# An fp32r attention and two-MLP kernel: the first MLP's down-product with tokens as weights, y turned by VectorE

## What was changed

`down` now has 128 tokens of g standing in the array and the 512 columns of w_out's chunk moving: three groups of 128 tokens, so three banks `acc[0..2]` with tokens on partitions and 512 features in the free dimension. The freed bank `acc[3]` serves `up` as the second of its two banks. y must be turned for the second MLP: VectorE empties each of the three banks with `nc.vector.transpose`, which turns every 32x32 square in its place, and the stores to DRAM put the squares where they belong: 16 stores a tile in runs of 32 values (128 bytes), four to each of the first four unit loads' places in SyncE's queue. ScalarE has no part in y any more. `y_dram` changes its layout, and reads of it have runs of 128 values. `down` waits for each bank by itself. The diff, without the declarations, the renamed calls and the reads of y:

```diff
@@ -65,6 +65,9 @@
 
 PAIRS = HEADS // 2
 HALF = TOK // 2
+GROUPS = TOK // P
+QUADS = P // CHUNK
+Y_STORES = 16 * QUADS * QUADS
 V_SLOTS = 4
 
 
@@ -137,7 +140,7 @@
         g_neg = at("g_neg", GR + 1536, [P, TOK])
         g_hi = at("g_hi", GR + 3072, [P, 2, TOK], F32R)
         g_lo = at("g_lo", GR + 6144, [P, 2, TOK], F32R)
-        y_stage = at("y_stage", YS, [P, KT, TOK])
+        y_stage = at("y_stage", YS, [P, GROUPS, MODEL])
         al = at("al", YS + 6144, [P, CH1])
 
         w_raw_more = y_stage.rearrange("p a b -> p (a b)").rearrange("p (i c) -> p i c", i=W_MORE)
@@ -310,11 +312,9 @@
 
             return acc[(2 * g + half) % 3]
 
-        def up_bank(first_tile, j):
-
-            if first_tile:
-                return h_ps if j else acc[3]
-            return pt_ps if j % 2 else h_ps
+        def up_bank(j):
+
+            return acc[3] if j % 2 else h_ps
 
         def score_parts(b):
 
@@ -542,42 +542,51 @@
 
                     if n + W_STAGE + W_MORE < W1_UNITS:
                         load_w(n + W_STAGE + W_MORE)
-            def store_y(t):
-                sp.wait_ge(y_act_done, t + 1)
-                sp.wait_ge(y_dve_done, t + 1)
-                sp.dma_start(y_dram[:, :, bass.ds(t * TOK, TOK)], y_stage[:, :, :]).then_inc(y_stored, 16)
+            def store_y(t, q):
+
+                rows = y_stage[CHUNK * q:CHUNK * (q + 1)].rearrange("p g (k m b) -> p m g k b", m=QUADS, b=CHUNK)
+                for m in range(QUADS):
+                    sp.dma_start(y_dram[CHUNK * m:CHUNK * (m + 1), bass.ds(t * GROUPS, GROUPS), :,
+                                        CHUNK * q:CHUNK * (q + 1)], rows[:, m]).then_inc(y_stored, 16)
 
             with sp.Fori(1, TILES - 2) as t:
-                store_y(t - 1)
+                sp.wait_ge(y_turned, t * GROUPS)
                 for c in range(HEADS):
+                    if c < QUADS:
+                        store_y(t - 1, c)
                     load_unit((t + 1) * HEADS + (c + 4), c % 2)
-            store_y(TILES - 3)
+            sp.wait_ge(y_turned, (TILES - 2) * GROUPS)
             for c in range(HEADS - 4):
+                store_y(TILES - 3, c)
                 load_unit((TILES - 1) * HEADS + c + 4, c % 2)
 
             def y_part(s, q, h):
 
-                return y_dram.rearrange("p (h q) n -> p h q n", h=2)[:, h:h + 1, q, s * TOK2:(s + 1) * TOK2]
+                return y_dram[:, s * TOK2 // P:(s + 1) * TOK2 // P, 2 * h + q, :]
+
+            def y_rows(y_in):
+
+                return y_in.rearrange("p t (g n) -> p (t g) n", n=P)
 
             def load_y_first():
-                sp.wait_ge(y_stored, 16 * 3)
+                sp.wait_ge(y_stored, Y_STORES * 3)
                 sp.wait_ge(up_done, (TILES - 1) * CH1)
                 sp.wait_ge(w_lo_done, W1_UNITS)
                 for h in range(2):
-                    sp.dma_start(y_in0[:, 2 * h:2 * h + 2].rearrange("p (h t) c -> p h (t c)", h=1), y_part(0, 0, h))\
+                    sp.dma_start(y_rows(y_in0[:, 2 * h:2 * h + 2]), y_part(0, 0, h))\
                         .then_inc(y_first[0], 16)
                 for h, y_in1 in enumerate((y_in1a, y_in1b)):
-                    sp.dma_start(y_in1.rearrange("p (h t) c -> p h (t c)", h=1), y_part(0, 1, h))\
+                    sp.dma_start(y_rows(y_in1), y_part(0, 1, h))\
                         .then_inc(y_first[1], 16)
 
             def load_y(s, q):
                 if q == 0:
-                    sp.wait_ge(y_stored, 16 * TILES)
+                    sp.wait_ge(y_stored, Y_STORES * TILES)
                     sp.wait_ge(ws_lo_done, PRODUCTS * PAIRS2 * s)
                 else:
                     sp.wait_ge(yc_lo_done, PRODUCTS * (2 * (s - 1) + 1))
                 for h in range(2):
-                    sp.dma_start(wr[:, 2 * h:2 * h + 2].rearrange("p (h t) c -> p h (t c)", h=1), y_part(s, q, h))\
+                    sp.dma_start(y_rows(wr[:, 2 * h:2 * h + 2]), y_part(s, q, h))\
                         .then_inc(y_loaded, 16)
 
             def load_ab(n):
@@ -632,6 +641,9 @@
 
             sp.wait_ge(x_lo_done, UNITS)
             load_y_first()
+            sp.wait_ge(y_turned, (TILES - 1) * GROUPS)
+            for q in range(QUADS):
+                store_y(TILES - 2, q)
             load_ab(0)
             for s in range(SUPERS):
                 first = s * PAIRS2
@@ -640,6 +652,9 @@
                         load_ab(n)
                     if n == 1:
                         load_wo()
+                        sp.wait_ge(y_turned, TILES * GROUPS)
+                        for q in range(QUADS):
+                            store_y(TILES - 1, q)
                         load_wo_last()
                     if 2 <= n <= PAIRS2:
                         for item in wo_items(n - 2):
@@ -929,12 +944,10 @@
             def up(t, j, x_at, first_tile, values=None, steps=range(KT)):
 
                 n = t * CH1 + j
-                h = up_bank(first_tile, j)
-                if not first_tile:
+                h = up_bank(j)
+                if not first_tile or j >= 2:
 
                     pe.wait_ge(g_done, n - 1)
-                elif j >= 2:
-                    pe.wait_ge(g_done, n)
                 if first_tile:
                     pe.wait_ge(w_lo_done, 2 * j + 1)
                 w = slot(2 * j)
@@ -957,14 +970,12 @@
                 pe.wait_ge(g_lo_done, n + 1)
                 if first_tile:
                     pe.wait_ge(w_lo_done, 2 * j + 2)
-                elif j == 0:
-
-                    pe.wait_ge(y_act_done, t)
-                    pe.wait_ge(y_dve_done, t)
                 w = slot(2 * j + 1)
-                for f in range(KT):
-                    c = slice(f * P, (f + 1) * P)
-                    last = three(acc[f][:, 0:TOK], w[:, 0, c], w[:, 1, c], g_hi[:, j % 2], g_lo[:, j % 2],
+                for i in range(GROUPS):
+                    if j == 0 and not first_tile:
+                        pe.wait_ge(y_turned, t * GROUPS - (GROUPS - 1 - i))
+                    m = slice(i * P, (i + 1) * P)
+                    last = three(acc[i][:, :], g_hi[:, j % 2, m], g_lo[:, j % 2, m], w[:, 0], w[:, 1],
                                  j == 0, j == CH1 - 1)
                 last.then_inc(down_done, 1)
 
@@ -1029,7 +1040,6 @@
             mix_early(PAIRS - 1, 0)
             mix_early(PAIRS - 1, 1)
             tile(0, 2)
-            pe.wait_ge(g_done, CH1)
             with pe.Fori(1, TILES - 2) as t:
                 tile(t, 2)
             tile(TILES - 2, 1)
@@ -1075,7 +1085,7 @@
                     elif n:
                         pe.wait_ge(c21_done, 2 * (n - 1) + mat + 1)
                     else:
-                        pe.wait_ge(y_act_done, TILES)
+                        pe.wait_ge(y_turned, TILES * GROUPS)
                 elif k == K_M5:
                     bank_of = y_ps[mat]
                     pe.wait_ge(u2_copied, 2 * n + mat + 1)
@@ -1108,7 +1118,7 @@
                     if s:
                         pe.wait_ge(o_dve_done, 4 * s)
                     else:
-                        pe.wait_ge(y_dve_done, TILES)
+                        pe.wait_ge(y_turned, TILES * GROUPS)
                 else:
                     pe.wait_ge(z_added, 2 * s + 2)
 
@@ -1147,7 +1157,7 @@
                         for mat in range(2):
                             if n == 0 and k == K_M1:
                                 if mat:
-                                    pe.wait_ge(g_done, TILES * CH1)
+                                    pe.wait_ge(g_done, TILES * CH1 - 1)
                                 open_bank(y_ps[mat], mat)
                             product(n, k, mat)
                         if n == 0 and k == K_M1:
@@ -1247,19 +1257,6 @@
                 if not first_tile or j >= 2:
                     act.wait_ge(down_done, n - 1)
                 nc.scalar.activation(g_hi[:, j % 2], g_raw[:, :], ACT.Copy).then_inc(g_hi_done, 1)
-
-            def empty_y(t):
-
-                act.wait_ge(down_done, (t + 1) * CH1)
-                if not isinstance(t, int) or t >= 1:
-                    act.wait_ge(y_stored, t * 16)
-                nc.scalar.activation(y_stage[:, 0], acc[0][:, 0:TOK], ACT.Copy)
-                nc.scalar.activation(y_stage[:, 1], acc[1][:, 0:TOK], ACT.Copy).then_inc(y_act_done, 1)
-
-            def store_y(t):
-                act.wait_ge(y_act_done, t + 1)
-                act.wait_ge(y_dve_done, t + 1)
-                act.dma_start(y_dram[:, :, t * TOK:(t + 1) * TOK], y_stage[:, :, :]).then_inc(y_stored, 16)
 
             def tile(t, attention):
                 first = isinstance(t, int) and t == 0
@@ -1300,8 +1297,6 @@
                         hi_unit(u + 3, c + 3, 1)
                         weights(3)
                         continue
-                    if c == 0 and not first:
-                        empty_y(t - 1)
                     if attention == 2 or c < HEADS - 1:
                         exps(u + 1, (c + 1) % 2, prob, prob)
```

(26 more changed lines are left out.)

## The computation

```python
x = attention(q, k, v, mem_k, mem_v)                    # 3072 x 512; chunks of 32 queries see 8 + 16 + 32 + 8 keys
h = x @ moe_w_in                                        # 3072 x 2048
g = np.maximum(h, 0.0) + moe_alpha * np.minimum(h, 0.0)
y = g @ moe_w_out                                       # 3072 x 512, the product that is changed
out = ((y @ moe2_w_a) * (y @ moe2_w_b)) @ moe2_w_out    # 3072 x 1536, back to 3072 x 512
```

## Where the time went without the edit

| | before |
|---|---|
| median of 3 executions | 1134.12 us (1134.08 to 1136.12) |
| the profiled execution | 1134.74 us, span 1132.9 us |
| PE busy | 1126.9 us, 99% |
| weight loads (PEld) | 1028.7 us, 91%, 188 ns for one of 128x128 |
| VectorE, ScalarE, GpSimd busy | 868.5 us (77%), 643.2 us (57%), 427.5 us (38%) |
| granted PE clock | 1.00 throughout |
| chain that ended last | PE 94%, POOL 3% |
| VectorE f32 operation of 128 elements (L1555), of 512 (L1853) | 283 ns, 686 ns |
| DMA queue q1 | 34528 packets, 128.14 MB, 33.2% of 16 engines' span |
| a unit load of attention, 576 KB | 3.7 us from issue to landing |

### One profiled run, no edit

The page is one execution under the profiler, slowest core; times in us unless marked ns, Lnnn a source line. Parts: engine busy times, 40 slices in busy tenths (PEclk is TensorE's granted clock), DMA queues, the critical chain, the costliest instruction groups (busy, mean ns, idle before and its releaser), DMA issues.

```text
span 1132.9 us, 18870 instructions
## 1 busy us (share of the span) xinstructions
PE 1126.9 (99%) x6006; PEld 1028.7 (91%) x6007; DVE 868.5 (77%) x2090; ACT 643.2 (57%) x1502; POOL 427.5 (38%) x405
## 2 busy tenths in 40 slices
PE   9999999999999999999999999999999999999998
PEld 7999999999999999999999888888888888888887
DVE  6888888888888888888444798997666897666675
ACT  7876656566666565655344555565445565444453
POOL 6997777777777776775244000000000000000000
PEclk9999999999999999999999999999999999999999
DMA  8353212112121121220212645578211178211054
GB/s 293 120 182 107 84 64 91 63 62 91 63 91 62 63 91 62 81 82 12 104 38 71 227 149 213 205 252 284 77 53 59 38 247 273 94 40 73 1 192 162
DMA packets 35800, 130.72 MB, mean 115 GB/s; under 512 B 3472, under 2 KB 7952, under 8 KB 33424
## 3 DMA queue, kind: packets, MB, share of 16 engines
q1 hardware_dynamic: 34528, 128.14, 33.2%
q10 hardware_dynamic: 1200, 1.70, 0.4%
HBM read 106.24 MB, written 23.59 MB: 115 GB/s over the span
## 4 chain that ended last, share of the span: by engine, by line
PE 94%; POOL 3%; DMA 1%; DVE 1%; issue 1%; ACT 1%; SPq 0%; DVEq 0%; POOLq 0%; ACTq 0%
PE bank L833 15%; PE bank L835 15%; PE bank L834 15%; PE bank L839 10%; PE bank L840 10%; PE bank L841 10%; PE pair_ps L839 5%; PE pair_ps L840 5%; PE pair_ps L841 5%; PE pair_ps L853 2%; PE pair_ps L924 2%; POOL w_first L730 1%; POOL kq L715 0%; DMA y_stage<-w 0%; DMA pairs_early<-pairs 0%
## 5 line engine op out<-in xcount | busy, mean ns | idle before, releaser
L774 POOL TENSOR_TENSOR g_lo<-g_raw,g_hi 128x384 fp32r<-128x384 f32 x96 | 97.5, 1016 | 78.8 <-ACT g_hi L1249 78.8
L840 PE MATMUL bank<-yc,ws 128*128 128x512 f32 x324 | 126.0, 389 | 0.0
L839 PE MATMUL bank<-yc,ws 128*128 128x512 f32 x324 | 126.0, 389 | 0.0
L841 PE MATMUL bank<-yc,ws 128*128 128x512 f32 x324 | 126.0, 389 | 0.0
L1249 ACT ACTIVATE g_hi<-g_raw 128x384 fp32r<-128x384 f32 x128 | 67.3, 526 | 92.2 <-DVE g_raw L1625 88.9
L1581 DVE STREAM_TRANSPOSE pt_turned<-prob 32x128 f32<-32x128 f32 x384 | 115.5, 301 | 4.6
L1211 ACT ACTIVATE prob<-prob,neg_max 96x128 f32<-96x128 f32 x220 | 85.7, 391 | 45.4 <-DVE neg_max L1555 45.2
L1625 DVE SCALAR_TENSOR_TENSOR g_raw<-g_neg,al,bank 128x384 f32<-128x384 f32 x128 | 78.7, 614 | 42.6 <-ACT g_neg L1241 39.6
L1241 ACT ACTIVATE g_neg<-bank 128x384 f32<-128x384 f32 x128 | 62.9, 491 | 81.0 <-PE bank L835 80.5
L1419 ACT ACTIVATE p_split<-p_all 128x512 fp32r<-128x512 f32 x126 | 77.2, 630 | 53.1 <-PE bank L841 39.3
L1601 DVE TENSOR_REDUCE x_raw<-pair_ps 64x384 f32<-64x768 f32 x56 | 53.2, 950 | 60.7 <-PE pair_ps L924 60.6
(11 more groups left out here) (197 smaller groups left out, 3227.6 us busy)
## 6 DMA issues: line engine op xcount, KB each, us to landing
wo_parts<-wo_dram SPq DMA_DIRECT2D x42, 768.0 KB, 4.8
u_raw<-units SPq DMA_DIRECT2D x53, 576.0 KB, 3.7
wr<-w_ab SPq DMA_DIRECT2D x18, 1024.0 KB, 5.1
wo_dram<-wo_stage SPq DMA_DIRECT2D x14, 768.0 KB, 8.7
y_dram<-y_stage SPq DMA_DIRECT2D x6, 768.0 KB, 4.2
out<-o_stage SPq DMA_DIRECT2D x9, 512.0 KB, 4.7
y_stage<-w SPq DMA_DIRECT2D x16, 256.0 KB, 2.9
wr<-y_dram SPq DMA_DIRECT2D x8, 512.0 KB, 5.6
```

Source lines behind the costliest of these rows:

```text
L774: nc.gpsimd.tensor_tensor(g_lo[:, j % 2], g_raw[:, :], g_hi[:, j % 2].bitcast(F32), ALU.subtract)\
L839: nc.tensor.matmul(out_ap, w_hi, m_hi, start=first, stop=False, skip_group_check=True)
L840: nc.tensor.matmul(out_ap, w_hi, m_lo, start=False, stop=False, skip_group_check=True)
L841: return nc.tensor.matmul(out_ap, w_lo, m_hi, start=False, stop=True, skip_group_check=True)
```

## Measured

Change in run time: +0.17%.

The changed kernel takes 1136.78 us in the median of 16 executions (one of them, at 3940 us, is an outlier and left out of the comparison); the kernel before, on the same chips, 1135.09 us. The ratio is 1.0017, with a 95% interval of 1.0010 to 1.0024: a small loss, about 2 us, where a gain of 4.5 us was forecast. The profiled execution's span is 1135.0 us against 1132.9.

What follows compares the result with a forecast made beforehand. The prediction took PE to bound the first MLP. From 1134.1 us it subtracted 5.5 us for fewer down-matmuls and added 1 us for stalls at tile boundaries: 1129.6 us, range 1127 to 1136.

Steps and rivals of the forecast that it cites:

- a gain of 4.5 us was forecast: Whole kernel: 5.5 us gained in the first MLP less 1 us of stalls, from 1134.1 to 1129.6 us; faster 0.68.
- PE bounds the first MLP, so fewer matmuls shorten it: First MLP: PE busy 70.00 of 70 us without gaps; 192 down-matmuls a tile become 144, columns unchanged.
- The price of a matmul of 512 columns is read from the second MLP (0.225 us): Down: 222 matmuls in 50 us of the second MLP give 0.2252 us each, against 0.1737 at 384 columns.
- a saving of 7.4 us (taken as 6): Down: 266.8 us before, 259.4 after; taken as 6 because the 512-column pitch may be nearer 0.227 us.
- The transposes on VectorE delay g_lo and stall PE by 0.1 to 0.2 us at six boundaries: Tile boundaries: three transposes take 2.1 us, sum of x 0.7 us later against 0.67 us slack; about 1 us over six.
- ScalarE's copies gain nothing: Emptying of y: ScalarE loses its copies, which PE doesn't wait for; no gain counted.
- The strongest way to slower: 6144 small packets a tile that cost like large ones: Stores of y: packets at 174 ns, 67 us a tile, delay unit loads and emptying; about 1150 us; slower overall 0.19.
- the 60 of the forecast's sum: Stores of y: 60 ns a packet, 23 us of each DMA engine in a 73 us tile, which unit loads should bear.

## Looking back

### Why the prediction was wrong

The main cause: the change made `down` alternate between two moving widths with `up`, 512 and 384 columns, and behind each change of width PE's matmuls come later than in an even stream. With 384 columns throughout they come every 173.3 ns, with 512 throughout every 226.7 ns. In turns, in the tile without attention, nine matmuls of 512 columns take 2081 ns instead of 2040, and the next six of 384 take 1067 ns instead of 1040. The kernel has 128 such groups of `down`; in most tiles attention matmuls stand beside some of them and the pattern differs a little. Added up over the trace, `down` takes 4.5 us more than its count at 226.7 ns would give and `up`, which wasn't changed, 2.8 us more than before. The saving of 384 matmuls was worth 5.0 us (1536 x 173.3 ns against 1152 x 226.7 ns). Hence a kernel that is 0.17% slower (1.0010 to 1.0024), about 2 us.

That the width does it and not the new operands was shown from both sides. With g standing and w moving but 384 columns wide, all distances in the tile without attention were even and the kernel took 1134.94 us, 1.0005 of the kernel before (0.9996 to 1.0015), although the transposes, the small stores and the new banks were still in it. With the old operands and 512-column downs in the last tile the changed kernel's sequence of distances returned to within a nanosecond. With two downs in a row, the second came at 226 or 227 ns throughout. And the kernel before has the same sequences itself, between 613 and 618 us, where its last `down` stands between 512-column matmuls of the second MLP: what the new mix of widths costs could have been read there before the change.

Point by point:

- *PE bounds the first MLP, so fewer matmuls shorten it.* Right about the bound: over 40 us of the last tile PE was busy 40.00 us before and after, and the loss lies in the distances between the starts of its matmuls.
- *The price of a matmul of 512 columns is read from the second MLP (0.225 us), and `up` stays as it is.* This is the step that failed. The second MLP's stream has one width; the new `down` takes turns with another. Its matmuls cost 230.6 ns each on average, and the six up-matmuls behind it pay too. A smaller error lay in dividing a window by its count of matmuls. The count takes in a matmul that only reaches into the window (222 in 50 us, where 226.7 ns a start make 220.6), and the other window held some of 512 columns at its end. So it gave 225.2 and 173.7 ns and a saving of 7.4 us (taken as 6), where the starts themselves give 226.7 and 173.3 ns and 5.0 us.
- *Of the Trainium skill,* the page "TensorE: Matmul & The Clock Gate", section "Back-to-back issue gap", gives columns / 2.4 + 2.5 ns for the distance of warm matmuls taken by themselves, which would be 162.5 and 215.8 ns for 384 and 512 columns, and about 131 ns at 512 columns for a stream in which every matmul has its weight load. The matmuls here have their weight loads, and the traces show 173.3 and 226.7 ns, which is columns / 2.4 + 13.3 ns. The trace agrees with neither figure, and the measurement decides.
- *The transposes on VectorE delay g_lo and stall PE by 0.1 to 0.2 us at six boundaries.* The size of a transpose was nearly right (0.672 us, 0.7 forecast), the delay was not: 0.7 us forecast, 0.16 us measured. At the boundary looked at, the three began 0.28 us earlier than the copies had and took 1.90 us, g_lo was ready 0.30 us before its use, and the trace lists no wait of PE for g_lo anywhere. The time between the starts of two tiles' emptyings rose from 74.08 to 74.35 us, which the distances account for (`up` 0.41 us more a tile, `down` 0.15 us less).
- *ScalarE's copies gain nothing.* Borne out so far as its busy time fell from 643 to 636 us and nothing came of it.
- *The strongest way to slower: 6144 small packets a tile that cost like large ones.* They took 13 ns each (not the 60 of the forecast's sum nor the 174 of this rival), 5 us of an engine's time in a tile of 74 us. With the stores of y in runs of 6144 bytes instead the kernel took 1137.57 us, 1.0024 of the kernel before: nothing was gained. The Trainium skill's page "DMA: Bandwidth & Descriptors", section "Specifications", wants at least 512 bytes a transfer for the line rate. The records agree in direction: 128 bytes in 13 ns are 10 bytes per ns of an engine, 1536 bytes in 74 ns are 21. With 36.4% of the engines' span taken, the lower rate cost this kernel no time.

What stays open is what inside PE makes the distances uneven. In these runs the pattern goes with the widths and not with the operands, the granted clock is 1.00 throughout, and between 384 and 256 columns it gives back some 7 ns a pair instead of costing 68. In the changed kernel's last tile nearly every weight load starts 2 to 4 ns behind the start of a matmul, where the distances are even as well as where they are not, so the records do not tell whether the loads or the matmuls set the pace. No run here looks deeper. Nor was an order with fewer changes tried over the attention tiles.

### What to carry to other kernels

When a stream of matmuls is to be regrouped, take the new price from a stream that has the same mix of widths (here the kernel before had one, a single `down` between 512-column products), and price the neighbours too: a matmul whose instruction isn't touched can become slower. Compare starts, not busy shares: here PE is 99% busy in both kernels, and a sum of distances between starts by kind of matmul shows in four rows where the gain went. Where a saving rests on 5 ns of a matmul's 227, equal widths, or two like products in a row, are part of the design.

### What the runs showed of the hardware that was not expected

- The distance from one matmul to the next depends on the widths of those before it, over nine or more matmuls. Behind a change from 384 to 512 columns: 229 233 236 224 231 236 228 233 231 and then 227 ns; from 512 to 384: 171 175 177 185 176 182 and then 173 ns. It repeats to about a nanosecond in every chunk of the last tile and in both orders of operands, and it stands in the kernel before as well.
- Between 384 and 256 columns the short ones come earlier than in their even stream (117 ns against 120).
- A 32x32-square transpose of 128x512 fp32 from PSUM takes VectorE 672 ns, about the time of this kernel's other operations of 512 elements (686 ns for the commonest of them in the second MLP).
- Packets of 128 bytes took 13 ns on average in the changed kernel, packets of 1536 bytes 74 ns in the kernel before.
